# Adding the squares of four pairs of heads on GpSimd before TensorE sums them over the partitions

## The diff under test

GpSimd gets a new function that adds the squares of pair p-1 to those of pair p, in place in `sq`. After a batch's three additions the last block holds the sum of the four pairs, and TensorE takes that block alone. GpSimd makes the addition of unit u-1 right after the decay of unit u. TensorE waits for the additions and no longer for the squares themselves.

```diff
+        s_sqa = sem("s_sqa")
...
-                for p in range(NP):
-                    pe.wait_ge(s_sq, NP * b + p + 1)
-                    for j in range(4):
-                        mm = pe.matmul(summed(b)[32 * j:32 * j + 32, :], ones[:, :], sq[:, p, j * Q4:(j + 1) * Q4],
-                                       start=p == 0, stop=p == NP - 1, skip_group_check=True)
+                pe.wait_ge(s_sqa, (NP - 1) * (b + 1))
+                for j in range(4):
+                    mm = pe.matmul(summed(b)[32 * j:32 * j + 32, :], ones[:, :], sq[:, NP - 1, j * Q4:(j + 1) * Q4],
+                                   start=True, stop=True, skip_group_check=True)
                 mm.then_inc(s_ss, 1)
...
+            def add_squares(u):
+
+                b, p = u // NP, u % NP
+                if p == 0:
+                    return
+                pool.wait_ge(s_sq, u + 1)
+                if p > 1:
+                    pool.wait_ge(s_sqa, (NP - 1) * b + p - 1)
+                pool.tensor_tensor(sq[:, p, :], sq[:, p, :], sq[:, p - 1, :], ALU.add).then_inc(s_sqa, 1)
...
                 decay(u)
-
+                if u:
+                    add_squares(u - 1)
+
+            add_squares(NA - 1)
             pool.wait_ge(s_wl, 7)
```

## The computation

```python
scores = scale * np.matmul(q, k.transpose(0, 1, 3, 2))       # (4, 8, 576, 64) inputs
attn_out = np.matmul(scores * Dmat, v)                       # Dmat: decay by distance, causal
x = attn_out.transpose(0, 2, 1, 3).reshape(B * S, H * D)     # 2304 tokens x 512
rms = np.sqrt(np.mean(x * x, axis=-1, keepdims=True) + 1e-06)
xn = x / rms * rms_g
g = xn @ w_gate                                              # 512 x 1536
h = (g * (1.0 / (1.0 + np.exp(-g))) * (xn @ w_val)) @ w_out  # 1536 x 512
h2 = h @ w_in                                                # 512 x 2048, then a clipped parabola
out = parabola(h2) @ w_out2                                  # 2048 x 512
```

## Baseline

| what | value |
|---|---|
| time, median of 3 executions | 862.78 us (859.81 to 867.05) |
| span of the profiled execution | 858.7 us (no time of its own is given beside the span) |
| TensorE matmul busy | 849.2 us, 99% of the span |
| VectorE busy | 659.8 us, 77% |
| ScalarE busy | 490.1 us, 57% |
| GpSimd busy | 161.9 us, 19%, all of it in the first 16 of 40 slices |
| PE on the chain that ended last | 93% |
| L725, the matmuls of `squares` | 128 instructions, 285 to 311 ns each, from 36.2 to 89.9 us |
| L2057, the decay on GpSimd | 16 of 1499 ns, 24.0 us |

### Profiler output for the unedited kernel

The page is one execution under the profiler, slowest core; times in us unless marked ns, Lnnn a source line. Parts: engine busy times, 40 slices in busy tenths (PEclk is TensorE's granted clock), DMA queues, the critical chain, the costliest instruction groups (busy, mean ns, idle before and its releaser), DMA issues.

```text
span 858.7 us, 17850 instructions
## 1 busy us (share of the span) xinstructions
PE 849.2 (99%) x7332; PEld 828.1 (96%) x7332; DVE 659.8 (77%) x883; ACT 490.1 (57%) x736; POOL 161.9 (19%) x107
## 2 busy tenths in 40 slices
PE   8999999999999999999999999999999999999998
PEld 5898999999999999999999999999999889999998
DVE  4698966477964876988757999776667988888884
ACT  4666644455654655544434579877778845433331
POOL 0335263445863555000000000000000000000000
PEclk9999999999999999999999999999999999999999
DMA  9992232333334534553151004342447564444442
GB/s 254 268 267 81 78 105 78 105 105 105 106 105 153 167 105 137 177 166 106 61 166 35 17 28 133 139 160 108 144 152 233 191 190 147 126 139 129 124 126 71
DMA packets 109008, 113.46 MB, mean 132 GB/s; under 512 B 6784, under 2 KB 85696, under 8 KB 108928
## 3 DMA queue, kind: packets, MB, share of 16 engines
q1 hardware_dynamic: 108928, 112.33, 41.8%
HBM read 74.55 MB, written 37.75 MB: 131 GB/s over the span
## 4 chain that ended last, share of the span: by engine, by line
PE 93%; DVE 3%; issue 1%; ACT 1%; DMA 1%; SPq 1%; DVEq 0%; ACTq 0%
PE pair L794 17%; PE pair L796 17%; PE pair L795 17%; PE pair L988 5%; PE pair L990 5%; PE pair L989 5%; PE pair L884 5%; PE pair L886 5%; PE pair L885 5%; PE pair L738 2%; PE pair L960 2%; PE pair L959 2%; PE pair L958 2%; PE pair L749 2%; PE pair L686 2%; PE pair L712 1%
## 5 line engine op out<-in xcount | busy, mean ns | idle before, releaser
L794 PE MATMUL pair<-xc,wc 128*128 128x288 f32 x672 | 199.5, 297 | 0.2
L795 PE MATMUL pair<-xc,wc 128*128 128x288 f32 x672 | 198.2, 295 | 0.0
L796 PE MATMUL pair<-xc,wc 128*128 128x288 f32 x672 | 197.6, 294 | 0.0
L1130 ACT ACTIVATE cp<-pair 128x576 f32<-128x576 f32 x160 | 103.5, 647 | 152.2 <-PE pair L796 144.9
L2064 POOL TENSOR_TENSOR wc<-wt,wc 128x512 fp32r<-128x512 f32 x78 | 122.1, 1588 | 118.4 <-ACT wc L1057 104.6
L794 PE MATMUL pair<-xc,wr 128*128 128x288 f32 x448 | 132.8, 296 | 0.5 <-ACT cp L1130 0.4
L795 PE MATMUL pair<-xc,wr 128*128 128x288 f32 x448 | 132.2, 295 | 0.0
L796 PE MATMUL pair<-xc,wr 128*128 128x288 f32 x448 | 131.7, 294 | 0.0
L794 PEld LDWEIGHTS pair<-xc,wc 128*128 128x128 f32 x672 | 125.9, 187 | 1.1 <-issue 0.9
L796 PEld LDWEIGHTS pair<-xc,wc 128*128 128x128 f32 x672 | 126.5, 188 | 0.0
L795 PEld LDWEIGHTS pair<-xc,wc 128*128 128x128 f32 x672 | 126.1, 188 | 0.0
(11 more groups left out here) (154 smaller groups left out, 1688.4 us busy)
## 6 DMA issues: line engine op xcount, KB each, us to landing
b_scratch<-cb SPq DMA_DIRECT2D x32, 576.0 KB, 2.9
a_scratch<-cb SPq DMA_DIRECT2D x24, 576.0 KB, 2.9
y<-a_scratch SPq DMA_DIRECT2D x16, 864.0 KB, 6.2
wt<-wB SPq DMA_DIRECT2D x72, 128.0 KB, 2.8
bt<-b_scratch SPq DMA_DIRECT2D x28, 256.0 KB, 2.7
bt<-b_scratch SPq DMA_DIRECT2D x56, 128.0 KB, 2.9
a_k<-kT SPq DMA_DIRECT2D x16, 288.0 KB, 5.9
a_q<-qT SPq DMA_DIRECT2D x16, 288.0 KB, 5.0
```

The source lines that it names most:

```text
L794: pe.matmul(o, wh, xh, start=FIRST[i] and j == 0, stop=False, skip_group_check=True)
L795: pe.matmul(o, wh, xl, start=False, stop=False, skip_group_check=True)
L796: mm = pe.matmul(o, wl, xh, start=False, stop=j == 1, skip_group_check=True)
L1130: act.activation(copied(g, n)[:, :, :], pair[(X, Q, X, X)[n]][:, :, 0:HALF], ACT.Copy).then_inc(s_c, 1)
```

## A guess before measuring

The prediction took TensorE to set the pace in the attention stage. Shorter sums against waits for additions came to about 0, delayed low halves added 0.7 us: 863.5 us, in a range of 860.2 to 867.0.

## Measured

The edit hardly moved the run time (+0.4%).

The changed kernel took 866.33 us (863.87 to 870.43, 22 executions), the kernel before 863.49 us (859.81 to 869.79, 22 executions, beside it). The ratio is 1.004, interval 1.0027 to 1.0053: slower by about 3.5 us (the two medians lie 2.8 us apart). The profiled execution has a span of 868.6 us and a time of 870.43 us, the slowest of the 22, so single stretches of it are read together with a second profile of the same kernel further down.

A forecast was written before the change was run, and what follows sets the result against it.

The forecast's parts named there:

- The saving of up to 2.5 us on TensorE: Attention stage, sums of squares of batches 0, 1 and 3: each 1.12 to 0.28 us, at most 2.5 us saved.
- The waits of batches 0 and 1: TensorE waits for GpSimd's last addition: 0.75 us in batch 0 (net 0.1 won), 0.95 us in batch 1 (0.1 lost).
- Batch 2: Third batch: the chain runs through a 3.26 us weight load, not its sum, so the saving falls into a wait.
- Batch 3 and the held-back low halves: Last additions end at 89.8 us against 89.03, nothing won; delayed low halves cost TensorE 0 to 2 us, 0.7 taken.

## Afterwards

### Why the prediction was right on the class and range, and short on the size

The forecast was 863.5 us within 860.2 to 867.0, no change by 1%. Against the 862.78 us it started from, that is 0.7 us slower. The kernel was 0.4% slower, about 3.5 us. That this still lies in the range is owed to its width: the saving, batch 2 and batch 3 were all taken too favourably.

**The main cause is GpSimd's additions for batches 2 and 3.** With additions for these two alone the kernel is 1.0055 (1.0033 to 1.0076) times the kernel before, all of the loss. With those of batches 0 and 1 alone it is 1.0011, where the kernel before run against itself gives 1.0012. The extra work on GpSimd falls where the attention stage runs out and VectorE makes the sums and low halves of the first weights (a low half is what is left of a value after its high half is taken off). Behind the weight sums VectorE makes the masked scores that TensorE needs. TensorE began the last unit's scores at 77.4 to 80.9 us in the six profiles with additions in batch 2 and no filler matmuls, and at 74.3 to 76.3 us in the seven without additions in batch 2.

**How the additions hold VectorE back is shown in part.** In five of the seven profiles with additions in batch 2 one or two of VectorE's later weight sums took 1.9 us instead of 0.7, each beside a GpSimd operation, which took 1.85 us instead of 1.4. The Trainium skill, page "SBUF — State Buffer", section "SBUF: two separate sides", says that of a VectorE operation with two SBUF inputs and a GpSimd operation that reads SBUF, whichever starts first has the shared ports for its whole length and the other stands. By that rule the VectorE sum that began at 76.41 us in the changed kernel's first profile, beside an addition that ended at 77.75, would end 0.68 us later, at 78.43; it ended at 78.31, so the trace agrees within 0.15 us. In the other two profiles, that of additions for batches 2 and 3 alone among them, the weight sums were no longer than in the kernel before, and the first began late instead, at 74.9 and 75.2 us against 71.8.

**It is not TensorE's wait for the additions.** With the additions written to a spare tile and TensorE left as it was, the kernel is 1.006 times the kernel before, although TensorE never waits for an addition. With the shorter sums besides, it is 1.0049. With each addition ahead of the decay instead of behind it, TensorE's waits for additions fall from 3.1 and 4.2 us in two profiles to 1.3 us, and the ratio stays at 1.0055.

**The saving of up to 2.5 us on TensorE: mis-sized, and not seen in the medians.** The prediction gave a group of 8 instructions a quarter of the time of 32, 0.28 us, and it took 0.45. One instruction of the group lasts 0.29 us from start to end and they overlap, so a short group is mostly the length of its last ones. That leaves 0.67 us a batch. With the shorter sums, three of four pairs left out and no additions at all, the kernel is 1.0009 (0.9992 to 1.0026) times the kernel before. TensorE arrives 1.3 us earlier at 65 us, but the first weights land at nearly the same time (71.5 against 71.8 us), so it waits 1.85 instead of 1.13 us for VectorE. Another part seems to go with the granted clock, whose mean stayed under 1.000 in all 12 executions: among executions of the same mean clock this kernel was 1.9 to 2.6 us faster than the kernel before. I had read the shares of the chain of waits as if TensorE set the pace there. The transfers were busy 0.87 to 1.02 of the time from 30 to 70 us, and the next thing that VectorE, and behind it TensorE, needed came from them.

**The waits of batches 0 and 1: right.** 0.75 and 0.95 us were forecast; the changed kernel measured 0.79 and 0.96 us, and with additions for these batches alone the two together are 1.8 us, against 1.3 us saved by the shorter sums. They cancel within 0.5 us, about as forecast.

**Batch 2: the step that failed.** The prediction said that its sum is off the chain of waits and so its saving falls into a wait, and put the batch at nothing. It did not count its additions. They put 1.4 us of GpSimd work each ahead of a low half and a decay, which in most profiles then fall on VectorE's first weight sums, and they held the sum itself back by 1.41 us in two profiles. TensorE waited up to 4.3 us for VectorE in this stretch where it waited 1.13. By the difference between additions in batches 2 and 3 and in batch 3 alone (1.0055 and 1.0023) this is about 2.8 us, roughly, since the two intervals overlap.

**Batch 3 and the held-back low halves: right in kind, probably too small.** For the low halves that wait beside GpSimd's last additions the prediction had 0 to 2 us and put in 0.7; the wait for the additions themselves it set off against the shorter sum. With additions for batch 3 alone the kernel is 1.0023 (1.0004 to 1.0043) times the kernel before, 2.0 us, of which the 1.0012 of the kernel before against itself may be a part. The last two additions took 3.75 us together instead of the forecast 3.0, beside VectorE operations of 1.9 to 2.0 us, and TensorE waited 1.81 us for them.

**Still open.** How much of the loss is standstill and how much the slower clock after it: a filler of matmuls kept the clock up in 5 of 12 executions (in none of 32 without it), but at 1.0044 (1.0023 to 1.0065) against 1.0053 its time did not separate. Sorted by mean clock, the changed kernel has medians of 866.02 us at 0.996 (13 executions) and 866.12 at 0.998 (7), the kernel before 865.08 (11), 863.59 (8) and 861.25 at 1.000 (57). At the same clock they lie only 0.9 to 2.5 us apart, so a good part of the loss may be that the clock falls in every execution of the changed kernel. This is a sorting, and no experiment. Also open is whether the additions slow the landing of the weights: with additions in batch 2 the first weight sum began at 71.8 to 75.2 us in seven profiles, without them at 71.5 to 73.4 in six (the run that moved the sums is left out).

### What to carry to other kernels

Before work is moved from a busy engine to an idle one, look at what the idle engine shares. GpSimd was idle 81% of the span, yet an operation of it beside a VectorE operation of two SBUF tiles cost VectorE up to 1.2 us, and the loss came where TensorE already waited for VectorE. Count an addition not only where its result is awaited but for everything behind it in the same queue, and ask of the saving whether the next input of the relieved engine comes any earlier: the shares of a chain of waits don't tell. Where the granted clock can fall, compare executions of the same mean clock as well as the medians.

### What the runs showed of the hardware

- GpSimd and VectorE in turns: with both at work on SBUF tiles, 128x512 f32 sums on VectorE took up to 1.91 us instead of 0.68, and 128x576 f32 operations on GpSimd up to 2.0 us instead of 1.39 to 1.41. VectorE's operation with PSUM as one source (L1463) kept its 0.7 us each beside GpSimd operations.
- The same standstill of TensorE can leave the granted clock or take it: after waits of 1.13 and 0.5 us for VectorE in one execution of the kernel before it stayed at 1.00, after 1.12 and 0.5 us in another it fell, to means of 0.85 in 75 to 80 us and 0.81 in 80 to 85. Of the 80 executions of the kernel before that ran beside the experiments, the 57 with a mean clock of 1.000 had a median of 861.25 us and the 11 with 0.996 one of 865.08 us. None of the changed kernel's 32 was above 0.998. At the lower level (1.2 of 2.4 GHz; 0.50 granted) a group of matmuls that takes 1.19 us took 2.16.

The clock by stretches in the changed kernel's first profile (stretch, length, busy time of each engine, clock, DMA share, GB/s), where it stood at 1.00 in the kernel before:

```profile
72.00:76.00 4.00, 4.00 (x53) 3.48 (x49) 1.33 (x1) 1.74 (x3) 1.47 (x2) 0.57 0.13 37
...
84.00:88.00 4.00, 4.00 (x46) 3.55 (x44) 3.79 (x9) 0.41 (x2) 0.98 (x1) 0.50 0.00 0
```
